# Attention in steps of two pairs of heads, with one q and block-diagonal states

## The chip, the cores and the metric

The kernel runs on one core of one Trainium2 chip. A core has five engines that work side by side, each with an instruction queue of its own: TensorE (PE in the profile, with its weight loads as PEld), VectorE (DVE), ScalarE (ACT), GpSimd (POOL) and SyncE (SP), and sixteen DMA engines that the queues of SP, ACT and POOL share. The engines wait for each other by semaphores. The metric is the time of one run in microseconds (us), lower is better.

## The reference

Three computations follow each other, in float32.

```python
# 1: gated linear attention: B, H, S, D = 4, 8, 768, 48
f = 1.0 / (1.0 + np.exp(-f_logit))
for t in range(S):
    state = f[:, :, t, :, None] * state + np.einsum('bhd,bhe->bhde', k[:, :, t], v[:, :, t])
    y[:, :, t] = np.einsum('bhd,bhde->bhe', q[:, :, t], state)
# 2: y as 3072 tokens of 384 features: x @ w_in (384 x 2048), leaky relu, @ w_out
# 3: each token goes to one of 8 experts (384 each, by the largest open gate logit),
#    then relu(x @ w1[e]) @ w2[e], 384 -> 1024 -> 384
```

## The kernel before, in words

**Precision.** The large products run as three float32r matmuls each: operands are split into a rounded part (hi) and a rest (lo), and hi*hi, lo*hi and hi*lo are added in PSUM (`three_products`, L1420 to L1422). Attention, the gates and the transposes are float32 matmuls, which the profile shows as two instructions each.

**Blocks and steps.** The 3072 tokens are 8 blocks of 384 (two a sequence); the 8 heads are 4 pairs. A pair's two heads lie at partitions 0 to 47 and 64 to 111 (HP = 112). Attention goes in chunks of 128 tokens, three a block, by the chunked form of the recurrence: q and k are scaled by running products of the gates (`logs` and `factors` on ACT, `cumulate` and `scale` on DVE). A step is one pair and one chunk, 12 a block; even blocks start a sequence, so their first chunk has no earlier state, and odd blocks end one, so their last chunk needs no new state and no keys. In a step PE computes

- `score` (L1365): k times q, one matmul of 256 columns. q is kept twice in the tile `qk`, once with the rows of one head and once with those of the other, the rest zero, so that one matmul over 112 rows gives both heads' scores beside each other;
- the keys turned to rows (L1371), copied to SBUF by ACT;
- then, one step later, `settle_step`: the update keys x values (L1385), the masked scores times values (L1392), and state times q (L1397), each a pair of column-split matmuls, one a head, into partitions 0 to 47 and 64 to 111. DVE masks the scores (`mask_scores`, L1053) and carries the state (`add_update`, `next_state`); ACT copies y out (`copy_y`).

`ship`, on ACT, then sends a pair's y through DMAs into the tile `xT`, features on partitions; ten DMAs a block. ACT rounds it (`split_x`: x_hi), DVE takes the rest (x_lo, L1087).

**The order** is written out in `schedule()`, which every engine follows. `opening()` holds block 0's attention and the preparation. After it come 128 slots, 16 a block: `up(t, j)`, nine matmuls of 384 columns into one of two PSUM banks `ps_h`, then ACT and DVE make the leaky relu (L889, L1092; the up after the next waits for it), then an attention step of a later block, the gate products of four slots in every fourth slot, and what `beside` lists (the gates' logs, sums, factors and scaling of coming pairs). Attention runs ahead: PACE = 14 slots for a block's attention, begun AHEAD = 1 slot earlier. The result g goes to DRAM by POOL's queue (`keep`).

**The opening's other work.** POOL loads w_in in four pieces and splits each into w_hi and w_lo in 16 parts (L709, L711), which the ups wait for. w_out is also loaded by rows in 16 tiles, turned by PE (`turn_out`, L1430, into a bank of `ps_heads`), copied by ACT and multiplied with w_gate (`gate_quarter`); 12 of the turns stand in the opening, 4 in the first slots. `warm` are matmuls without use that keep PE busy.

**Queues.** SP loads gates, q and k (`load_keys`), values and w_out tiles in one order; a load of q and k waits until the same pair's last step of the block before has been settled. Waits of one queue hold up all that stands behind them.

After the ups come the downs with the routing, and the eight experts; neither is changed but for the place of one routing tile.

Of the kernel before, what the change touches and what calls it, by code (L numbers as in the profile page):

```python
# [30 lines left out]
P = 128  # L31
# [19 lines left out]
STEPS = PAIRS * CB  # L51
# [17 lines left out]
WIN = 4  # L69
Y_SLOTS = 3  # L70
OUT_SLOT = 102
AHEAD = 1
IDLE_GATHER, IDLE_SPLIT = 38, 8
TURN_SLOTS = 5
TURNS = {3: 1, 4: 1, 5: 1, 6: 1, 7: 1, 8: 1, 9: 1, 10: 1, 11: 1}
LATE_TURNS = 4
# [5 lines left out]
def gated_attention_two_mlps(nc, qkf, v, w_in, w_out, w_gate, w1, w2, out):  # L82
# [4 lines left out]
    with ctx:  # L87
# [10 lines left out]
        qk = sb("qk", [P, PAIRS, 4, BLK])  # L98
# [8 lines left out]
        scores = sb("scores", [P, 2, 2, P])  # L107
        k_rows = sb("k_rows", [P, 2, HP])
        state = sb("state", [HP, PAIRS, 2, HD])
        state_sum = sb("state_sum", [HP, PAIRS, HD])  # L110
        y_pair = sb("y_pair", [P, Y_SLOTS, BLK])
# [76 lines left out]
        carve = carver(qk_flat[:, RAW_PAIRS * 2 * BLK:])  # L188
# [18 lines left out]
        y_area = ps_y[0:HP, 0:P]  # L207
        update_area = ps_u[0:HP, 0:HD]
        key_area = ps_k[:, 0:HP]
        score_area = ps_heads[:, 0, 0:2 * P].rearrange("p (h n) -> p h n", h=2)  # L210
        turn_area = ps_heads[:, 1, 0:DM]
# [16 lines left out]
        halves_zeroed = sem("halves_zeroed")  # L228
        consts = sem("consts")
        const_steps = sem("const_steps")  # L230
        w_hi_done = sem("w_hi_done")
        w_lo_done = sem("w_lo_done")
# [91 lines left out]
        def attention_step(n):  # L324

            t, i = divmod(n, STEPS)
            group, r = divmod(i, 2 * CB)
            return t, 2 * group + r % 2, r // 2

        def keys_before(n):  # L330

            t, i = divmod(n, STEPS)
            return sum(STEPS if u % 2 == 0 else STEPS - PAIRS for u in range(t)) + \
                sum(1 for u in range(t * STEPS, n) if has_keys(u))
# [6 lines left out]
        def previous_step(n):  # L341

            t, hp, cb = attention_step(n)
            if cb > 0:
                return n - 2
            return next(u for u in range((t - 1) * STEPS, t * STEPS) if attention_step(u)[1:] == (hp, CB - 1))

        def last_step(m):

            t, hp = divmod(m, PAIRS)  # L350
            return next(u for u in range(t * STEPS, (t + 1) * STEPS) if attention_step(u)[1:] == (hp, CB - 1))

        def settle(n):
            yield "settle", n
            t, hp, cb = attention_step(n)
            if cb == CB - 1:
                yield "ship", t, hp

        def opening():
# [9 lines left out]
            for m in (2, 3):  # L369
                yield "logs", m  # L370
            beside = {0: [("cumulate", 2)], 1: [("factors", 2), ("cumulate", 3)], 2: [("scale", 2), ("factors", 3)],
                      3: [("scale", 3)]}
            f = 0
            yield "warm", WARM_FIRST
            for n in range(STEPS):
                yield "score", n
                if n > 0:
                    yield from settle(n - 1)
                for what in beside.get(n, ()):
                    yield what  # L380
                for _ in range(TURNS.get(n, 0)):
                    yield "turn_out", f
                    if f % 4 == 0 and f > 0:
                        yield "gate_out", f // 4 - 1
                    f += 1
                yield "warm", WARM_STEP
            yield from settle(STEPS - 1)
            while f < FT - LATE_TURNS:
                yield "turn_out", f
                f += 1  # L390
            yield "gate_out", FT // 4 - 2
            yield "logs", 4
            yield "cumulate", 4
            yield "split", 0, 0
            yield "split", 0, 1
            yield "logs", 5
            yield "cumulate", 5
            yield "split", 0, 2
            yield "factors", 4
            yield "scale", 4  # L400

        def schedule():
# [7 lines left out]
            first = {n // (2 * CB): slot for slot, ns in at.items() for n in ns if n % (2 * CB) == 0}  # L410
            beside = {}
            for m in range(6, NB * PAIRS):
                start = first[m // 2] - (4 if m % 2 else 8) if m > 7 else m - 5
                for i, what in enumerate(("logs", "cumulate", "factors", "scale")):
                    beside.setdefault(start + i, []).append((what, m))
            waiting = None
            for slot in range(NB * FT):
# [5 lines left out]
                if slot == 0:  # L423
                    yield "factors", 5
                    yield "scale", 5
                if slot < LATE_TURNS:
                    yield "turn_out", FT - LATE_TURNS + slot
                if slot == LATE_TURNS:
                    yield "gate_out", FT // 4 - 1
                    yield "turn_gates", 0  # L430
                if slot % FT == GATE_LAG and slot > FT:
                    yield "join", slot // FT - 1
                for n in at.get(slot, ()):
                    yield "score", n
                    if waiting is not None:
                        yield from settle(waiting)
                    waiting = n
                if slot not in at and waiting is not None and waiting == ALL_STEPS - 1:
                    yield from settle(waiting)
                    waiting = None  # L440
                if slot >= GATE_LAG and (slot - GATE_LAG) % 4 == 3:
                    yield "gate", *divmod((slot - GATE_LAG) // 4, FT // 4)
# [7 lines left out]
        for what, *a in schedule():  # L450
            if what == "settle" and has_keys(a[0]):
                n = a[0]
                t, hp, cb = attention_step(n)
                if t % 2 == 0 and cb == 0:
                    update_read[keys_before(n)] = (state_ready, len(state_before) + 1)
                else:
                    sum_after[n] = len(sum_after) + 1
                    update_read[keys_before(n)] = (sum_ready, sum_after[n])
                if cb < CB - 1:
                    state_before[n + 2] = len(state_before) + 1  # L460
            elif what == "score":
                t, hp, cb = attention_step(a[0])
# [65 lines left out]
        def gates_at(m, h):  # L528

            return qk[64 * h:64 * h + HD, m % PAIRS, 3, :]  # L530
# [15 lines left out]
        def _(sp):  # L546
# [9 lines left out]
            def load_keys(m):  # L556
# [8 lines left out]
                for h in range(2):  # L565
                    sp.dma_start(qk[64 * h:64 * h + HD, hp, h:3:2 - h, :], src[h][:, 0:2, at]).then_inc(qk_in[hp], 16)
# [7 lines left out]
            def load_out_tile(f):  # L574

                reached(sp, out_turned, f - WIN + 1)
                sp.dma_start(out_slots[f % WIN], w_out[f * P:(f + 1) * P, :]).then_inc(out_tile_in[f % WIN], 16)

# [12 lines left out]
            for f in range(9):  # L591
                load_out_tile(f)
            for m in (4, 5):
                load_gates(m)
            for m in (4, 5):
                load_keys(m)
                load_values(m)
            for f in range(9, 13):
                load_out_tile(f)
            for m in (6, 7):  # L600
                load_gates(m)
            for f in range(13, FT):
                load_out_tile(f)
            for m in (6, 7):
                load_keys(m)
                load_values(m)
            for m in range(2 * PAIRS, 3 * PAIRS):
                load_gates(m)
            for m in range(2 * PAIRS, NB * PAIRS):
                load_keys(m)  # L610
                load_values(m)
                if m + PAIRS < NB * PAIRS:
                    load_gates(m + PAIRS)
# [57 lines left out]
        def _(pool):  # L671

            nc.gpsimd.memset(qk[32:64, 2:4, 3], 0.0).then_inc(gates_zeroed[1], 1)
# [11 lines left out]
            pool.wait_ge(consts, 7)  # L685
            nc.gpsimd.memset(qk[32:64, 2:4, 0:3], 0.0).then_inc(zeroed[1], 1)
# [1014 lines left out]
```

## Time and profile before

| | |
|---|---|
| median of 3 runs | 898.58 us (895.99 to 899.0) |
| the profiled execution | 898.55 us, its span 896.8 us |
| PE busy | 851.1 us, 95% of the span |
| DVE, ACT, POOL busy | 491.8, 372.5, 227.4 us |
| mean granted TensorE clock | 0.982 of full speed |
| DMA | 123.69 MB, mean 138 GB/s |

The span reaches from the first to the last instruction. The matmuls' ends in the profile are modelled and overlap, so a PE that is busy is not PE at its peak; the distance between the starts of two groups says what the first one costs. Full speed of the clock is 2.4 GHz, and the chip also grants half of it, 1.2 GHz.

### The profile page before, as it was taken

How to read it: one execution, taken by the hardware profiler on the slowest of the kernel's cores; microseconds unless marked ns; L12 is line 12 of the kernel's file. 1: busy time of each engine (PE TensorE's matmuls, PEld its weight loads, DVE VectorE, ACT ScalarE, POOL GpSimd, SP SyncE). 2: the span in 40 equal slices, each digit the busy share in tenths (PEclk: the TensorE clock that was granted, in tenths of full speed). 3: DMA queues.
4: the chain of work that ended last, by engine and by line, in shares of the span. 5: the costliest groups of instructions: out<-in, count | busy, mean ns of one | idle time of the engine just before them, and what ended most of it. 6: DMA issues, size and time to landing. Idle time of an engine off the chain costs nothing.

```text
span 896.8 us, 16824 instructions
## 1 busy us (share of the span) xinstructions
PE 851.1 (95%) x6389; PEld 755.3 (84%) x6389; DVE 491.8 (55%) x1270; ACT 372.5 (42%) x826; POOL 227.4 (25%) x226
## 2 busy tenths in 40 slices
PE   6879999999999999999999999999899999999995
PEld 4667777777777787888988898989899999999995
DVE  8256667665665664544788888888512222222120
ACT  5354555454544543443323433323223454444431
POOL 5810000000000000120000000000005777777741
PEclk9969999999999999999999999999899999999998
DMA  7833444443434423664454444434314454455510
GB/s 216 229 119 114 137 141 123 138 137 119 138 120 145 140 89 110 227 212 126 135 173 117 148 146 130 132 96 127 97 57 144 144 185 163 145 171 179 163 58 26
DMA packets 59976, 123.69 MB, mean 138 GB/s; under 512 B 8336, under 2 KB 37392, under 8 KB 59904
## 3 DMA queue, kind: packets, MB, share of 16 engines
q1 hardware_dynamic: 44928, 75.82, 29.5%
q0 software_dynamic: 10368, 41.89, 13.0%
q10 hardware_dynamic: 4608, 5.02, 2.0%
q8 instruction: 46, 0.75, 0.4%
q14 instruction: 26, 0.21, 0.1%
HBM read 83.37 MB, written 34.60 MB: 132 GB/s over the span
## 4 chain that ended last, share of the span: by engine, by line
PE 78%; DVE 11%; DMA 3%; ACT 2%; ACTq 2%; issue 2%; SPq 1%; POOL 0%; DVEq 0%; POOLq 0%
PE ps_h L1420 14%; PE ps_h L1422 12%; PE ps_h L1421 12%; PE ps_heads L1365 4%; PE ps_heads L1420 3%; PE ps_heads L1422 3%; PE ps_heads L1421 3%; PE ps_gate L1469 2%; PE ps_u L1420 2%; DVE g_lo L1112 2%; PE ps_gate L1420 2%; PE ps_u L1422 2%; PE ps_u L1421 2%; PE ps_y L1392 2%; PE ps_gate L1422 2%
## 5 line engine op out<-in xcount | busy, mean ns | idle before, releaser
L1420 PE MATMUL ps_h<-x_hi,w_hi 128*128 128x384 f32 x576 | 206.9, 359 | 9.2 <-DVE x_lo L1087 8.7
L1421 PE MATMUL ps_h<-x_lo,w_hi 128*128 128x384 f32 x576 | 194.5, 338 | 0.0
L1422 PE MATMUL ps_h<-x_hi,w_lo 128*128 128x384 f32 x576 | 194.4, 337 | 0.0
L1420 PEld LDWEIGHTS ps_h<-x_hi,w_hi 128*128 128x128 f32 x576 | 108.9, 189 | 42.1 <-issue 26.0
L1092 DVE TENSOR_TENSOR w_raw<-ps_h,w_raw 128x384 f32<-128x384 f32 x128 | 71.2, 556 | 122.0 <-ACT w_raw L889 121.7
L918 ACT ACTIVATE g_hi<-qk 128x384 fp32r<-128x384 f32 x128 | 67.1, 525 | 166.7 <-PE ps_h L1422 90.7
L717 POOL DMA_DIRECT2D g_kept<-w_raw x64 | 34.7, 542 | 330.4 <-DVE w_raw L1092 330.4
L889 ACT ACTIVATE w_raw<-ps_h 128x384 f32<-128x384 f32 x128 | 62.5, 488 | 117.0 <-PE ps_h L1422 116.8
L1421 PEld LDWEIGHTS ps_h<-x_lo,w_hi 128*128 128x128 f32 x576 | 109.2, 190 | 0.0
L1422 PEld LDWEIGHTS ps_h<-x_hi,w_lo 128*128 128x128 f32 x576 | 109.1, 189 | 0.0
L763 POOL TENSOR_TENSOR w_lo<-w_raw,w_hi 128x1536 fp32r<-128x1536 f32 x28 | 97.9, 3510 | 38.2 <-ACT w_hi L962 38.0
L1344 DVE SCALAR_TENSOR_TENSOR g_lo<-ps_h,g_hi 128x384 fp32r<-128x384 f32 x64 | 35.6, 557 | 120.9 <-ACT g_hi L976 120.9
L1112 DVE TENSOR_TENSOR g_lo<-qk,g_hi 128x384 fp32r<-128x384 f32 x128 | 69.9, 557 | 27.8 <-ACT g_hi L918 24.7
L1420 PE MATMUL ps_heads<-w_hi,g_hi 128*128 128x384 f32 x192 | 68.0, 354 | 3.8 <-DVE g_lo L1112 3.8
L540 POOL DMA_DIRECT2D x_rows<-cum_rel x21 | 11.2, 541 | 216.3 <-ACT cum_rel L926 216.3
L1422 PE MATMUL ps_heads<-w_hi,g_lo 128*128 128x384 f32 x192 | 64.9, 338 | 0.0
L1421 PE MATMUL ps_heads<-w_lo,g_hi 128*128 128x384 f32 x192 | 64.9, 338 | 0.0
L1365 PE MATMUL ps_heads<-qk 112*128 112x256 f32 x192 | 58.8, 387 | 2.3 <-DVE scores L1053 2.1
L976 ACT ACTIVATE g_hi<-ps_h 128x384 fp32r<-128x384 f32 x64 | 31.4, 491 | 63.3 <-PE ps_h L1422 63.3
L962 ACT ACTIVATE w_hi<-w_raw 128x1536 fp32r<-128x1536 f32 x32 | 47.4, 1482 | 12.5 <-DMA w_raw<-w 12.5
L1420 PE MATMUL ps_h<-w_hi,g_hi 128*128 128x384 f32 x128 | 46.4, 363 | 0.1
L1053 DVE TENSOR_TENSOR scores<-ps_heads,causal 128x256 f32<-128x256 f32 x96 | 39.8, 415 | 9.7 <-PE ps_heads L1365 9.7
(218 smaller groups left out, 1696.9 us busy)
## 6 DMA issues: line engine op xcount, KB each, us to landing
g_kept<-w_raw POOLq DMA_DIRECT2D x64, 384.0 KB, 2.9
qk<-g_kept SPq DMA_DIRECT2D x64, 384.0 KB, 3.2
w_raw<-w SPq DMA_DIRECT2D x32, 768.0 KB, 4.6
qk<-qkf SPq DMA_DIRECT2D x64, 144.0 KB, 2.9
vals<-v SPq DMA_DIRECT2D x32, 144.0 KB, 3.7
qk<-qkf SPq DMA_DIRECT2D x60, 72.0 KB, 2.3
x_rows<-cum_rel POOLq DMA_DIRECT2D x21, 192.0 KB, 4.2
xT<-y_pair ACTq DMA_DIRECT2D x48, 72.0 KB, 3.5
```

The source lines that it names most:

```text
L763: nc.gpsimd.tensor_tensor(place(w_lo, q), w_raw[:, n % 2].rearrange("p (k f) -> p k f", k=tiles), place(w_hi, q).bitcast(F32), ALU.subtrac ...
L889: nc.scalar.activation(g_full[:, j % RING, :], ps_h[j % 2][:, 0:BLK], ACT.Copy, scale=0.01)\
L918: nc.scalar.activation(g_hi[:, n % GB, :], g_raw[:, slot, n % 2 * BLK:(n % 2 + 1) * BLK], ACT.Copy)\
L962: nc.scalar.activation(place(w_hi, q), w_raw[:, n % 2].rearrange("p (k f) -> p k f", k=tiles), ACT.Copy).then_inc(ew_hi_done, 1)
L1053: nc.vector.tensor_tensor(scores[:, n % 2], score_area, causal[:].unsqueeze(1).to_broadcast([P, 2, P]), ALU.mult)\
L1092: nc.vector.tensor_tensor(g_full[:, j % RING, :], ps_h[j % 2][:, 0:BLK], g_full[:, j % RING, :], ALU.max).then_inc(g_ready, 1)
L1112: nc.vector.tensor_tensor(g_lo[:, n % GB, :], g_raw[:, (n // 2 + 2) % RAW_PAIRS, n % 2 * BLK:(n % 2 + 1) * BLK], g_hi[:, n % GB, :].bitcas ...
L1344: nc.vector.scalar_tensor_tensor(out=g_lo[:, f % GB, :], in0=ps_h[f % 2][:, 0:CAP], scalar=0.0, in1=g_hi[:, f % GB, :].bitcast(F32), op0=A ...
L1365: nc.tensor.matmul(score_area, qk[0:HP, hp, 2, chunk], qk[0:HP, hp, 0:2, chunk], start=True, stop=True)\
L1420: nc.tensor.matmul(to, a_hi, b_hi, start=start, stop=False)
L1421: nc.tensor.matmul(to, a_hi, b_lo, start=False, stop=False)
L1422: last = nc.tensor.matmul(to, a_lo, b_hi, start=False, stop=stop)
```

## The change

- A step is now two pairs and one chunk (`STEPS` = 6 a block). A *visit* in a slot is `keys(n)`, `carry(n-1)`, `score(n)` and `settle(n-1)`.
- q is kept once. The score of each head is a matmul of its own over the 48 rows of that head (row halves), each head into its own PSUM bank.
- A pair's two states lie block-diagonally (48 x 48 twice in 112 x 112, the rest zero), so that one matmul a pair gives state times q for both heads, ahead of the scores on values.
- DVE's and ACT's instructions of a step take both pairs at once (mask 128x512, key copy 128x224, y copy 112x256).
- `ship` moves from ACT's queue to SP's, between SP's loads. After the ships of two pairs come the next block's loads of two pairs.
- The turns of w_out go through the two `ps_h` banks in the opening (10 of 16) and through `ps_heads` in slots 1, 3 and 5 (6 of 16); the first stands ahead of visit 1.
- ACT rounds parts 2 to 7 of w_in beside visits 3 to 5 (`round_in`); POOL waits for it there.
- AHEAD is 2, block 1's visits stand in slots 0, 2, ... 10; the gates stand beside a visit where one is near; x is split in a new order at the end of the opening; some clears are shorter.

The core of the diff (new lines of `order`, PE, DVE, SP and ACT):

```diff
+        def visit(n, before):
+            yield "keys", n
+            if before is not None:
+                yield "carry", before
+            yield "score", n
+            if before is not None:
+                yield from settle(before)
...
-                at.setdefault(i + 1 if t == 1 else (t - 1) * PACE - AHEAD + i * PACE // STEPS, []).append(n)
+                at[i * 2 if t == 1 else (t - 1) * PACE - AHEAD + i * PACE // STEPS] = n
...
+            def carry(n):
+                g = attention_step(n)[1]
+                if has_state(n):
+                    pe.wait_ge(state_ready, state_before[n])
+                    reached(pe, y_copied, n)
+                    for i in range(2):
+                        nc.tensor.matmul(y_area[:, i, :], state[:, 2 * g + i].rearrange("p h e -> p (h e)")[:, 0:HP],
+                                         qk[0:HP, 2 * g + i, 0, chunk_of(n)], start=i == 0, stop=False)
...
-                nc.tensor.matmul(score_area, qk[0:HP, hp, 2, chunk], qk[0:HP, hp, 0:2, chunk], start=True, stop=True)\
-                    .then_inc(scores_done, 1)
+                for i in range(2):
+                    for h in range(2):
+                        rows = slice(64 * h, 64 * h + HD)
+                        last = nc.tensor.matmul(score_area[:, h, i, :], qk[rows, 2 * g + i, 1, chunk_of(n)],
+                                                qk[rows, 2 * g + i, 0, chunk_of(n)], start=True, stop=True)
+                last.then_inc(scores_done, 1)
...
-                q = qk[0:HP, hp, 0:2, :]
-                nc.vector.tensor_tensor(q, q, log_f[0:HP, m % 2, :].unsqueeze(1).to_broadcast([HP, 2, BLK]), ALU.mult)\
-                    .then_inc(q_scaled, 1)
+                q = qk[0:HP, hp, 0, :]
+                nc.vector.tensor_tensor(q, q, log_f[0:HP, m % 2, :], ALU.mult).then_inc(q_scaled, 1)
...
+            for m in range(PAIRS, NB * PAIRS):
+                ship(*divmod(m, PAIRS))
+                if m % 2 == 1:
+                    for later in (m + PAIRS - 1, m + PAIRS):
+                        if later < NB * PAIRS:
+                            load_keys(later)
+                            load_values(later)
+                        if later + PAIRS < NB * PAIRS:
+                            load_gates(later + PAIRS)
...
+            def round_in(j):
+                g = j // 4
+                raw = w_raw[:, g % 2].rearrange("p (k f) -> p k f", k=KT)[:, :, j % 4 * P:(j % 4 + 1) * P]
+                act.wait_ge(wraw_in[g % 2], 16 * (g // 2 + 1))
+                nc.scalar.activation(w_hi[:, 0, :].rearrange("p (k f) -> p k f", k=KT)[:, :, j * P:(j + 1) * P], raw,
+                                     ACT.Copy).then_inc(w_hi_rounded, 1)
...
+                if j in ROUNDED_AHEAD:
+                    pool.wait_ge(w_hi_rounded, j - ROUNDED_AHEAD.start + 1)
```

## Rows read from the trace of the kernel before

**Rows 1.** Busy us (and instructions) of each engine by stage, clock, DMA share, GB/s.

```profile
0.00:54.00 54.00, 35.55 (x345) 26.78 (x345) 31.59 (x71) 25.80 (x67) 34.01 (x51) 0.91 0.80 220
54.00:416.00 362.00, 354.51 (x2627) 287.41 (x2631) 220.76 (x549) 174.93 (x466) 37.27 (x78) 0.99 0.43 136
416.00:897.00 481.00, 461.05 (x3422) 441.11 (x3414) 239.44 (x651) 171.77 (x293) 156.08 (x97) 0.98 0.43 130
```

**Rows 2.** Groups of PE's instructions, 54 to 416: count, busy us, mean ns.

```profile
L1365 PE MATMUL ps_heads<-qk 112*128 112x256 f32 x168 | 51.3, 386 | 1.4 <-DVE scores L1053 1.3
```

**Rows 3.** Timeline of PE: a full step between two ups; a step without keys.

```profile
256.70 0.33 PE L1422 MATMUL ps_h<-x_hi,w_lo 128*128 128x384 f32 x1
256.87 0.60 PE L1365 MATMUL ps_heads<-qk 112*128 112x256 f32 x2
257.30 0.26 PE L1371 MATMUL ps_k<-ident,qk 112*128 112x112 f32 x1
257.49 0.29 PE L1385 MATMUL ps_u<-vals,k_rows 128*48 128x48 f32 x4
257.61 0.39 PE L1392 MATMUL ps_y<-scores,vals 128*48 128x128 f32 x4
257.83 0.39 PE L1397 MATMUL ps_y<-qk,state 112*48 112x128 f32 x4
258.15 0.44 PE L1420 MATMUL ps_h<-x_hi,w_hi 128*128 128x384 f32 x1
258.43 0.34 PE L1421 MATMUL ps_h<-x_lo,w_hi 128*128 128x384 f32 x1
...
267.12 0.59 PE L1365 MATMUL ps_heads<-qk 112*128 112x256 f32 x2
...
268.22 0.45 PE L1420 MATMUL ps_h<-x_hi,w_hi 128*128 128x384 f32 x1
```

**Rows 4.** Waits of PE, 54 to 416: us in total, times, longest.

```profile
PE ps_h L1420 <- DVE x_lo L1087: 8.7, 5, 4.4
```

**Rows 5.** The longest wait at a block border, and the stretch around it.

```profile
204.93 0.44 PE L1420 MATMUL ps_h<-x_hi,w_hi 128*128 128x384 f32 x1 [2.04 <-DVE x_lo L1087]
...
200.00:210.00 10.00, 7.96 (x51) 6.50 (x50) 5.07 (x12) 4.90 (x13) 0.54 (x1) 0.83 0.38 113
```

**Rows 6.** Timeline of ACT ahead of that wait.

```profile
201.49 1.17 ACTq L870 DMA_DIRECT2D xT<-y_pair  x2
```

**Rows 7.** Groups of DVE's instructions, 54 to 416.

```profile
L1092 DVE TENSOR_TENSOR w_raw<-ps_h,w_raw 128x384 f32<-128x384 f32 x128 | 71.2, 556 | 122.0 <-ACT w_raw L889 121.7
L1053 DVE TENSOR_TENSOR scores<-ps_heads,causal 128x256 f32<-128x256 f32 x84 | 34.8, 414 | 0.0
```

**Rows 8.** DMA issues, 54 to 400: KB each, median us to landing; SP's timeline.

```profile
qk<-qkf SPq DMA_DIRECT2D x48, 144.0 KB, 2.9
...
xT<-y_pair ACTq DMA_DIRECT2D x42, 72.0 KB, 3.4
...
179.97 0.80 SPq L566 DMA_DIRECT2D qk<-qkf  x2
```

**Rows 9.** The chain that ended last, in the opening: start, us, what.

```profile
11.51 8.68 DMA out_tile<-w_out
...
51.71 0.88 DVE cum_rel L1022
...
53.43 0.48 DVE x_lo L1087
...
53.96 0.69 PE ps_h L1420
```

**Rows 10.** Timeline of the opening: the last y, and POOL's last pieces.

```profile
41.79 1.17 ACTq L870 DMA_DIRECT2D xT<-y_pair  x2
...
45.48 0.99 POOL L711 TENSOR_TENSOR w_lo<-w_raw,w_hi 128x384 fp32r<-128x384 f32 x1
...
47.00 0.99 POOL L711 TENSOR_TENSOR w_lo<-w_raw,w_hi 128x384 fp32r<-128x384 f32 x1
```

**Rows 11.** DMA issues of the whole run.

```profile
out_tile<-w_out SPq DMA_DIRECT2D x12, 192.0 KB, 5.6
```

More of the change, by code:

```diff
@@ L50 @@
 CB = BLK // P
-STEPS = PAIRS * CB
+GROUPS = PAIRS // 2
+STEPS = GROUPS * CB
 ALL_STEPS = BATCHES * BLOCKS * STEPS
@@ L326, in attention_step, with pairs_of @@
             t, i = divmod(n, STEPS)
[L327 to L334, printed above, removed]
+            return (t, *divmod(i, CB))
+        def pairs_of(n):
+            g = attention_step(n)[1]
+            return slice(2 * g, 2 * g + 2)
         def has_keys(n):
@@ L415, in schedule @@
                     beside.setdefault(start + i, []).append((what, m))
+            gates = {}
+            for i in range(NB * FT // 4 - 1):
+                early = max(4 * i + GATE_LAG + 3, GATE_FIRST)
+                beside_visit = [slot for slot in range(early, 4 * i + 8) if slot in at]
+                gates[(beside_visit or [early])[0]] = i
             waiting = None
@@ L422, in schedule @@
                 yield "up", t, j
[L423 to L427, printed above, removed]
+                if slot < LATE_TURNS and slot % 2 == 1:
+                    for f in range(2):
+                        yield "turn_out", FT - LATE_TURNS + slot - 1 + f, at[slot - 1] + 1
+                if slot == 2:
+                    yield "gate_out", 2
                 if slot == LATE_TURNS:
-                    yield "gate_out", FT // 4 - 1
-                    yield "turn_gates", 0
-                if slot % FT == GATE_LAG and slot > FT:
+                    yield "gate_out", 3
+                if slot % FT == GATE_LAG + 2 and slot > FT:
                     yield "join", slot // FT - 1
[L433 to L438, printed above, removed]
+                if slot in at:
+                    yield from visit(at[slot], waiting)
+                    waiting = at[slot]
+                elif waiting == ALL_STEPS - 1:
+                    yield "carry", waiting
                     yield from settle(waiting)
                     waiting = None
-                if slot >= GATE_LAG and (slot - GATE_LAG) % 4 == 3:
-                    yield "gate", *divmod((slot - GATE_LAG) // 4, FT // 4)
+                if slot in gates:
+                    yield "gate", *divmod(gates[slot], FT // 4)
+                if slot == LATE_TURNS:
+                    yield "turn_gates", 0
                 yield from beside.get(slot, ())
@@ L594, in _ @@
                 load_gates(m)
+            for f in range(WIN, WIN + 3):
+                load_out_tile(f)
+            for hp in range(2):
+                ship(0, hp)
             for m in (4, 5):
@@ L937, in _ @@
                     factors(*a)
-                elif what == "score" and has_keys(*a):
+                elif what == "keys" and has_keys(*a):
                     copy_keys(*a)
@@ L941, in _ @@
                     copy_y(*a)
-                elif what == "ship":
-                    ship(*a)
+                elif what == "round_in":
+                    round_in(*a)
                 elif what == "split":
@@ L1479, in join_rows @@
                 last.then_inc(joined, 1)
+            turned_late = 0
             for what, *a in schedule():
-                if what == "score":
-                    score(*a)
+                if what == "keys":
+                    turn_keys(*a)
+                elif what == "carry":
+                    carry(*a)
+                elif what == "score":
+                    score(*a, turned_late)
                 elif what == "settle":
```

305 lines of the change are left out of this document (159 added, 146 removed).

## The prediction

> **What bounds the kernel now.** I read the busy time by stage first. The span has three parts: an opening of 54 us, a stage of 362 us in which the 128 ups and the attention steps of blocks 1 to 7 share TensorE, and 481 us of downs and experts that the change does not enter [rows 1]. In the middle stage PE is busy 354.5 of 362 us, DVE 221, ACT 175: PE's own work is the time there, and only what takes work off PE, or makes it wait, counts. Next, PE's list for this stage: the 168 score instructions are the 84 steps of seven blocks, at two instructions a matmul [rows 2]; 68 of the steps have keys and an update by the schedule, the last chunk of an odd block none. The timeline then gives the price of a step as the distance between starts, since the ends overlap [rows 3]: score 0.43, keys 0.19, update 0.12, scores on values 0.22, state on q 0.32, in all 1.28 us from 256.87 to 258.15. Two things in it are not products. The state group takes 0.32 where the like group before it takes 0.22: 0.10 us to leave the column-split form. And the first matmul of the next up takes 0.28 where the others take 0.17: another 0.11. A step costs 1.39 us with that. A step without keys is 1.10 (267.12 to 268.22), 1.21 with the entry of the up.
>
> The waits come last: PE stands 8.7 us for x_lo, 4.4 of them before the first up, so 4.3 at block borders [rows 4]; the longest, 2.04 us, is followed by a clock of 0.83 over 10 us [rows 5], which is 3.4 us at 1.2 GHz for 2.4, a loss of 1.7. Before it ACT stands 1.17 us issuing two of y's DMAs, with the rounding of x queued behind [rows 6].
>
> **The change, part by part.** The sum is made against the profiled execution, 898.55 us (span 896.8 and 1.75 around it); the median of the runs is 898.58, so no shift is needed.
>
> *PE's work in the middle stage.* Before: 84 steps, of which 56 are full (1.39), 16 have no keys and update (1.21), and 12, the first chunks of even blocks, have no state (1.39 less one 0.22, 1.17): 77.8 + 19.4 + 14.0 = 111.2 us. After: 42 visits of two pairs. Keys are two transposes, 0.37. The state, block-diagonal, is one matmul a pair with all 112 columns and 128 columns of q: half of the 0.43 that 256 columns take, so 0.43 for two pairs, as much as two column-split groups before. Updates and scores on values stay two column-split groups each, 0.24 and 0.44. The score falls from one matmul of 256 columns, half of whose q was zero, to two matmuls of 128 columns on 48 rows each; for two pairs four of 0.213. No row shows two row halves at work together. From below: they overlap fully, as the two column halves do (L1392: two matmuls of 128 columns in 0.22, where one takes 0.213), 0.43 for four. From above: they run one after the other, 0.85, what two steps pay now. I take 0.43, since the column halves are the nearest row, and add 0.11 for one more change of form in a visit, at the price of the entry of the up. A full visit is then 0.37 + 0.43 + 0.43 + 0.24 + 0.44 + 0.11 + 0.10 + 0.11 = 2.23; without keys 1.62; without state 1.80. With 28, 8 and 6 of them: 62.4 + 13.0 + 10.8 = 86.2 us. **Term A: -25.0 us.** With no overlap 18.1 us (42 x 0.43) are lost of it, -6.9; with no price for the third form it is -29.6.
>
> The Trainium skill, "TensorEngine Tiling (Array Packing)", Key Properties, says that changing the tiling form, not just the tile, drains TensorE. It speaks against this visit, which passes through three forms where a step passed through two. The trace agrees that a change costs, 0.10 to 0.11 us [rows 3]; if both sides of the row-split group paid that, A would be 42 x 0.11 = 4.6 us smaller. The same page's Gotcha 1 says that row tiles write different banks; the change gives each head its own bank, so nothing there forbids the overlap.
>
> *DVE and ACT.* The mask grows to 128x512: by 0.414 for 256 and 0.556 for 384 columns [rows 7] some 0.70 us an instruction, half as many; q's scaling loses half of its columns; two sums and two states become one of each. All less in total, and DVE has 141 us free. In one slot it is a longer burst: mask 0.70, sum and state 0.7, a scan with its subtraction 1.7, then the leaky relu 0.56, 3.7 us, against about 4 us from the middle of a visit until the second up after it needs that relu. I cost it at nothing; if the cover is gone it is a few tenths in some ten slots, which the range holds.
>
> *Block borders.* y's DMAs (ten a block) leave ACT, so the rounding of x no longer stands behind them, and the last y of a block settles one slot earlier. SP issues a DMA in 0.40 us (0.80 for two [rows 8]), five for two pairs in 2.0, landing takes 3.4: x is whole 6 us after the visit, with three to five slots (6 to 12 us) of ups in hand. Of the 4.3 us I take **-3 (B)**; bounds -4.3 and, if SP is late at every border, +4.
>
> *What queues behind on SP.* A ship now stands ahead of the next block's q and k. They are asked for after the copy of y (0.4), five issues (2.0) and their own two (0.8), and land 2.9 later [rows 8]: 6.1 us after the visit. DVE's scaling of them stands two slots later: two ups (3.2), a visit up to its mask and update (2.8): it is reached at 6.0. Before, it stood four slots after the request. Behind it wait leaky relus and with them the second next up, which has about 0.7 us of slack. I take 0.25 us for 13 groups, **+3 (C)**; bounds 0 and 26 (2 us each).
>
> *Opening.* The first up starts at 53.96, behind DVE's x_lo, which stood behind two cumulates [rows 9]; new order: the splits of x go first. The first w_out tile lands at 20.2 [rows 9]; the DMA engines are at 0.80 of their time over the whole opening [rows 1], so I leave it at 20. Then five times a visit (2.2) and, before and behind it, three transposes and two warming matmuls (0.9, at 0.19 each as a key transpose), 15.5 in all; a quarter of the gates 0.7 (three rounds of 0.22), about 2 us (a guess from DVE's queue) of waiting for the scaling of pairs 2 and 3, the last carry and settle 0.9: attention ends near 39.5, against the last issue of y at 41.79 [rows 10]. SP then issues five ships (2.0), four gate loads (1.6) and the tenth w_out tile; a tile takes 5.6 us to land in the median [rows 11], so its turn, its copy and the last split of x on ACT and DVE (four operations of 0.5) end near 51. **D: -3.5**; bounds -9 (tile at once) and +3. GpSimd's w_lo (1.5 us a piece, rounding included [rows 10]) waits for ACT's rounding of pieces 2 to 7 beside visits 3 to 5, near 30 us; the first leaky relu wants 12 pieces, near 47 after the third load; just in time.
>
> *Two more late turns*: six transposes at the 0.19 of a key transpose [rows 3], **E: +1.1**. Gates move beside visits, where most already are: 0. The clears, the new places of the routing's tiles and two slots of PACE: hidden under loads or ups, 0.
>
> Sum: -25.0 - 3 + 3 - 3.5 + 1.1 = -27.4; 898.55 - 27.4 = 871.2, **871 us**.
>
> **Rivals.** (1) *The row halves don't overlap*: A is -6.9, 871 + 18.1 = **889**. For: no row shows it; against: column halves overlap, and each half has its own rows and bank. (2) *Late q and k, the slower side*: at each of 13 groups DVE stands 2 us at the scaling, PE 2 us at the up behind it, and the clock falls as after the wait at 204.93, 1.7 more [rows 5]: 13 x 3.7 = 48 in place of 3, **916**. It decides from 30.4 / 13 = 2.3 us a group on, that is, when q and k land some 2 us later than worked out. For: the slack shrinks from four slots to two; against: the median landing is 2.9. (3) *The opening grows*: GpSimd's pieces or the tenth tile come late and the first up starts at 59; -3.5 turns into +5, **880**. For: pieces 2 to 7 now wait for ACT behind visits; against: GpSimd had all sixteen pieces by 48 before [rows 10]. (4) *It doesn't do what it says*: visits gain nothing, because waits inside them replace the work; within 0.3% of 898.6.
>
> **Numbers.** Forecast 0.66 (own range 862 to 879), rival 1 0.16, rival 3 0.09, rival 2 0.06, rival 4 0.03. A difference under 0.3% (2.7 us) can't be told from none here. Faster: 0.66 + 0.16 + 0.09 = 0.91; same 0.03; slower 0.06. The range 860 to 890 takes in rivals 1 and 3 and the low bounds of B, C and D together with A at -25; outside are rivals 2 and 4 and what is lower still.
>
> **What would show it.** A: score groups of 48 rows with about 0.43 us from first start to the next group, visits of 2.2 us; 0.85 is rival 1. B: x_lo waits at borders under 1.3 us in sum. C: DVE waits before the scaling, and PE waits on the leaky relu, 3 us in sum. D: first up near 50. Downs and experts still take 481 us. The prediction is wrong if visits take over 2.7 us, or PE's idle time in the middle stage grows.

## The result and the profile after

The kernel after takes 891.12 us (median of 10 runs, 887.02 to 893.56), the kernel before 899.54 beside it (895.71 to 903.17): a ratio of 0.990, with an interval of 0.988 to 0.992. It is faster by 8.4 us; forecast were 27.4, and 891 lies just outside the range of 860 to 890. The profiled execution took 891.65 us, 6.9 less than that of before, at a mean clock of 0.974.

The first view is the busy time by stage of the kernel after, cut at the first up and at the last matmul of the ups (columns as in [rows 1]).

```profile
0.00:54.77 54.77, 33.96 (x319) 28.44 (x319) 32.50 (x57) 25.42 (x62) 29.77 (x44) 0.82 0.73 201
54.77:400.81 346.04, 332.96 (x2667) 285.38 (x2668) 205.70 (x439) 161.87 (x387) 37.47 (x78) 0.99 0.45 143
400.81:889.90 489.09, 469.30 (x3433) 448.95 (x3432) 241.04 (x654) 172.69 (x295) 156.63 (x98) 0.98 0.42 129
```

Cut in the same way, before has 53.96, 359.59 and 483.25. So the opening gives back 0.8, the middle gains 13.6 where 23.9 were forecast (-25 - 3 + 3 + 1.1), and the part behind the ups, where nothing was expected, is 5.8 longer. PE's busy time in the middle falls to 333 of 346: it now stands 13 us in that stage, where it stood 7.5 [rows 1], and that growth is one of the two signs by which the prediction called itself wrong.

A visit is what it was forecast to be. This is PE's timeline of the kernel after, one full visit up to the next up, in answer to [rows 3].

```profile
64.01 0.41 PE L1408 MATMUL ps_k<-ident,qk 112*128 112x112 f32 x2
64.25 0.60 PE L1418 MATMUL ps_y<-qk,state 112*112 112x128 f32 x4
64.79 0.71 PE L1432 MATMUL ps_heads<-qk 48*128 48x128 f32 x8
65.43 0.38 PE L1450 MATMUL ps_u<-vals,k_rows 128*48 128x48 f32 x8
65.65 0.61 PE L1458 MATMUL ps_y<-scores,vals 128*48 128x128 f32 x8
66.19 0.44 PE L1483 MATMUL ps_h<-x_hi,w_hi 128*128 128x384 f32 x1
66.47 0.34 PE L1484 MATMUL ps_h<-x_lo,w_hi 128*128 128x384 f32 x1
```

From start to start: keys 0.24, state on q 0.54, score 0.64, update 0.22, scores on values 0.54; 2.18 in all, and the up's first matmul takes 0.28, 0.11 more than the others. 2.29 against the 2.23 of term A. This visit's keys take longer than most: in the median of the 20 visits from 60 to 400 us that hold all five groups the keys take 0.19, the other groups the same as here, in all 2.12, and 2.23 with the entry of the up.

The waits say what is new (the kernel after, 54 to 401: us in total, times, longest).

```profile
PE ps_k L1408 <- DVE qk L1090: 7.1, 11, 1.3
PE ps_h L1483 <- DVE x_lo L1126: 6.7, 4, 2.4
...
DVE qk L1087 <- DMA qk<-qkf: 21.8, 12, 4.1
```

The first row answers to nothing in before: 11 visits stand at their first product because DVE has not yet scaled k. The second is the row of [rows 4]; less the first up's 2.4 it holds 4.3 us at the borders, as before. The third is DVE's own, at the loads of q and k.

Here is one place of the first row, in the timeline of the kernel after, PE and DVE together.

```profile
118.61 0.56 DVE L1131 TENSOR_TENSOR w_raw<-ps_h,w_raw 128x384 f32<-128x384 f32 x1 [1.09 <-ACT w_raw L934]
...
119.08 0.55 DVE L1087 TENSOR_TENSOR qk<-qk,log_f 112x384 f32<-112x384 f32 x1
...
119.22 0.33 PE L1485 MATMUL ps_h<-x_hi,w_lo 128*128 128x384 f32 x1
119.55 0.55 DVE L1090 TENSOR_TENSOR qk<-qk,cum_rel 112x384 f32<-112x384 f32 x1
...
120.15 0.41 PE L1408 MATMUL ps_k<-ident,qk 112*128 112x112 f32 x2 [0.60 <-DVE qk L1090]
```

DVE is free from 117.52 to 118.61 and has nothing that it may do: its order puts the leaky relu of the last up (118.61) ahead of the scaling, and that relu waits for ACT, which takes the up's result at 118.10. The scaling of q and k then ends at 120.1. No DMA is in it. The up in between began its last matmul at 119.22; these start 0.17 apart, so the visit could have begun at 119.39, and 0.76 us are lost, more than the 0.60 shown, since the modelled end of the matmul (0.33) covers part of the gap.

The second view of the borders: DVE and PE in the timeline of the kernel after, at the border near 109.

```profile
107.65 0.56 DVE L1087 TENSOR_TENSOR qk<-qk,log_f 112x384 f32<-112x384 f32 x1 [1.56 <-DMA qk<-qkf]
...
108.59 0.55 DVE L1126 TENSOR_TENSOR x_lo<-xT,x_hi 128x384 fp32r<-128x384 f32 x1
...
109.20 0.44 PE L1483 MATMUL ps_h<-x_hi,w_hi 128*128 128x384 f32 x1 [2.25 <-DVE x_lo L1126]
```

x_lo now stands behind a scaling that waits for q and k, which SP asked for after the ships of y. That is not the whole wait: PE stood from 106.95 on, and ACT's rounding of the same piece (x_hi) itself began only at 106.60, after waiting 1.54 us for y's DMAs. The window behind it shows a clock of 0.83, as after the wait of [rows 5]:

```profile
110.00:120.00 10.00, 9.55 (x63) 8.59 (x62) 5.44 (x12) 4.49 (x11) 0.99 (x2) 0.83 0.25 95
```

The end of the opening, from the chain that ended last in the kernel after (start, us, what), answers to [rows 9]:

```profile
35.14 2.64 DVE cum_rel L1072
...
42.03 0.52 SPq L614
...
45.12 0.58 SPq L576
...
46.79 0.42 SPq L576
...
47.26 3.97 DMA out_tile<-w_out
...
51.27 0.56 PE ps_h L1495 x3
...
54.77 0.69 PE ps_h L1483
```

GpSimd's splitting of w_in stands beside that chain: its last w_lo ends at 55.6 here and at 48.0 before. This is the timeline of the kernel after, DVE and POOL.

```profile
35.14 2.63 DVE L1072 TENSOR_TENSOR cum_rel<-cum_rel 112x384 f32<-112x384 f32 x1
35.38 1.97 POOL L763 TENSOR_TENSOR w_lo<-w_raw,w_hi 128x384 fp32r<-128x384 f32 x2
...
52.53 1.00 POOL L763 TENSOR_TENSOR w_lo<-w_raw,w_hi 128x384 fp32r<-128x384 f32 x1
52.79 1.92 DVE L1126 TENSOR_TENSOR x_lo<-xT,x_hi 128x384 fp32r<-128x384 f32 x2 [5.27 <-ACT x_hi L924]
```

From 35 to 55.5 us DVE starts eight such operations of 384 columns, all beside a w_lo of GpSimd, and they take 0.85 to 2.63 us each; the five from 22 to 29 us, with GpSimd idle, take 0.55 to 0.56.

Last, what no term of the prediction held. In the experts, 107 matmuls of 384 columns follow each other without a gap; their first and last start are, in the timeline of PE, before:

```profile
802.25 0.33 PE L1421 MATMUL ps_h<-x_lo,w_hi 128*128 128x384 f32 x1
...
820.62 0.34 PE L1422 MATMUL ps_u<-w_hi,g_lo 128*128 128x384 f32 x1
```

and after:

```profile
794.29 0.33 PE L1484 MATMUL ps_h<-x_lo,w_hi 128*128 128x384 f32 x1
...
812.95 0.34 PE L1485 MATMUL ps_u<-w_hi,g_lo 128*128 128x384 f32 x1
```

That is 106 distances in 18.37 us, 173.3 ns each, and in 18.66, 176.0 ns, with the same instructions. The mean distance of all such neighbours is 174.7, 174.3 and 173.5 ns in ups, downs and experts of before, and 176.0, 176.3 and 175.9 of after.

### The profile page after: what moved, and what is told of

Its sections match the earlier page's. It is cut to its first block, busy times and chain, and to the rows that moved or that the text cites. A ratio compares the mean times of both kernels' runs of the same rounds, so it can differ in the third digit from the quotient of the medians.

```text
span 889.9 us, 16543 instructions
## 1 busy us (share of the span) xinstructions
PE 836.2 (94%) x6417; PEld 762.8 (86%) x6417; DVE 479.2 (54%) x1148; ACT 360.0 (40%) x744; POOL 223.9 (25%) x219
## 4 chain that ended last, share of the span: by engine, by line
PE 71%; DVE 15%; DMA 5%; SPq 3%; issue 3%; ACT 2%; POOL 0%; DVEq 0%; ACTq 0%; POOLq 0%
PE ps_h L1483 12%; PE ps_h L1485 11%; PE ps_h L1484 11%; PE ps_heads L1483 3%; PE ps_heads L1484 3%; PE ps_heads L1485 3%; PE ps_heads L1432 3%; DVE g_lo L1151 2%; DMA qk<-qkf 2%; PE ps_gate L1534 2%; PE ps_u L1483 2%; PE ps_gate L1483 2%; PE ps_u L1485 2%; PE ps_u L1484 2%; PE ps_gate L1484 2%
## 5 line engine op out<-in xcount | busy, mean ns | idle before, releaser
L1483 PE MATMUL ps_h<-x_hi,w_hi 128*128 128x384 f32 x576 | 204.0, 354 | 7.6 <-DVE x_lo L1126 6.7
L1094 DVE TENSOR_TENSOR scores<-ps_heads,causal 128x512 f32<-128x512 f32 x48 | 33.1, 689 | 27.1 <-PE ps_heads L1432 27.0
L1483 PE MATMUL ps_gate<-w_hi,g_hi 128*128 128x384 f32 x128 | 44.9, 350 | 0.0
```

What stands on the lines that cost most here:

```text
L1094: nc.vector.tensor_tensor(scores[:, n % 2], score_area, causal[:].unsqueeze(1).unsqueeze(1).to_broadcast([P, 2, 2, P]), ALU.mult)\
L1483: nc.tensor.matmul(to, a_hi, b_hi, start=start, stop=False)
```

## The experiments

Ratios are against runs of the kernel before on the same chip: 899.69 us for the first four experiments (19 runs), 900.80 for the next four (7), 900.61 for the last four (7).

**Is the slower matmul the kernel's or the chip's?** The two kernels again, side by side, and the kernel after with xT and the tiles behind it moved. With q narrowed and the tiles of a step widened, x_hi and x_lo, g_hi and g_lo, the operands of these matmuls, lie 384 bytes lower in SBUF than before; w_hi and w_lo lie where they were.

> The kernel before once more, for a profile on the chip on which the other kernels of this group run. In the two traces the float32r matmuls of 384 columns start 173.6 ns apart before and 175.8 ns after, in the ups, the downs and the experts alike; 3456 of them make 7.6 us. Theory CHIP (the two traces come from two chips, or one chip at two times): here the distance is that of the kernel after on the same chip, within 0.4 ns. Theory PLACE (the change moved the operands x_hi, x_lo, g_hi and g_lo by 384 bytes in SBUF): here it is 173.6, and the kernel after on this chip has 175.8.

> The kernel after once more, as the base of this group. Theory PLACE: 175.8 ns between float32r matmuls, 2.2 ns more than the kernel before has on this chip; the time is 0.988 to 0.992 of the kernel before. Theory CHIP: the same distance as the kernel before has here; the ratio is the same, since the comparison was always made on one chip, and the missing microseconds have to be found in waits alone.

```diff
         y_pair = sb("y_pair", [P, PAIRS, BLK])
+        sb("shift", [P, 96])
         xT = sb("xT", [P, 2, KT, BLK])
```

> The kernel after with 384 bytes left empty ahead of xT, so that xT, x_hi, x_lo, g_hi, g_lo, turned and gate_out lie at the addresses that they had in the kernel before. Theory PLACE: the distance of float32r matmuls falls from 175.8 to 173.6 ns and the time by 7 us against the kernel after, to some 0.982 of the kernel before. Theory CHIP: distance and time as in the kernel after, within 2 us.

On one chip the kernel before has 174.6, 174.3 and 173.6 ns (901.85 us) and the kernel after 176.0, 176.1 and 175.8 (891.91, ratio 0.991, 0.988 to 0.994): it is the kernel's. With an unused tile of 384 bytes ahead of xT they fall to 174.0, 174.3 and 173.5, and the time to 886.59 (ratio 0.984, 0.977 to 0.991), 5.3 us less. The part behind the ups takes 483.3 us, 487.6 in the kernel after beside it; the middle stays at 347, with 17 us from 50 to 390 at half clock where the kernel after has 10. The same stretch of the experts, in PE's timeline of this run, takes 18.37 us again:

```profile
790.58 0.33 PE L1485 MATMUL ps_h<-x_lo,w_hi 128*128 128x384 f32 x1
...
808.95 0.34 PE L1486 MATMUL ps_u<-w_hi,g_lo 128*128 128x384 f32 x1
```

**Why 0.64 for the score?** The order of its four matmuls, one head after the other instead of in turns:

```diff
-                for i in range(2):
-                    for h in range(2):
+                for h in range(2):
+                    for i in range(2):
```

> The kernel after with the four score matmuls of a visit in another order: both pairs of one head, then both pairs of the other (before: the heads in turn). Theory STAGGER (a matmul is two instructions; instructions start in order, each as soon as its own half of the rows is free, so neighbours of two halves overlap by one instruction): the group takes 0.85 us instead of 0.64, since one half now works through four instructions ahead of the other, and the time grows by 42 x 0.2 = 8 to 9 us. Theory FORM (the 0.64 is 0.43 of fully overlapped work and 0.21 of two changes of form): the order of the four is free, 0.64 and the same time. Theory SERIAL (no overlap at all): the same time as well, but then 0.85 in both orders, which the trace of the kernel after already speaks against.

891.92 us (0.991, 0.987 to 0.994). The group takes as long as ever; PE's timeline of this run:

```profile
304.49 0.72 PE L1432 MATMUL ps_heads<-qk 48*128 48x128 f32 x8
305.14 0.39 PE L1450 MATMUL ps_u<-vals,k_rows 128*48 128x48 f32 x8
```

0.65 is neither 0.85, four matmuls after each other, nor 0.43. The starts of the eight instructions, which the view merges into one line, settle it. In the kernel after they come in twos, 7 ns apart, at 0, 0.21, 0.33 and 0.44 us (medians of 41 visits), and the update starts at 0.65; by head they are 13 ns apart at the same times. So the row halves overlap in either order, two instructions together taking 0.11, and the 0.21 above 0.43 are 0.10 behind the first start and 0.10 behind the last.

**What is the wait for k: the plan, or late loads?** The second pair's gates one slot earlier; and, against it, SP loading q, k and values ahead of the ships, in the old places.

```diff
-                start = first[m // 2] - (4 if m % 2 else 8) if m > 7 else m - 5
+                start = first[m // 2] - (5 if m % 2 else 8) if m > 7 else m - 5
```

> The kernel after with the logs, sums, factors and scaling of the second pair of each group one slot earlier (five slots ahead of the group's first visit, not four; the scaling then ends two slots ahead). In the kernel after PE waits 7.0 us in eleven to thirteen places, nearly all of 0.53 to 0.60 us, for k_scaled at the first visit of a group. Theory PLAN: this wait is the second pair's scaling, which DVE begins only after the leaky relu of the slot before, 2.15 us after that up, while the next up takes 1.57; here it goes, and the time falls by 6 us against the kernel after (0.993 of it), more where the clock is spared. Theory LATE (the wait is q and k that land late behind the ships on SP): the scaling waits for the same landing, and the time stays within 2 us.

```diff
             for m in range(PAIRS, NB * PAIRS):
+                if m % 2 == 0 and m + PAIRS < NB * PAIRS:
+                    for later in (m + PAIRS, m + PAIRS + 1):
+                        load_keys(later)
+                        load_values(later)
                 ship(*divmod(m, PAIRS))
                 if m % 2 == 1:
                     for later in (m + PAIRS - 1, m + PAIRS):
-                        if later < NB * PAIRS:
-                            load_keys(later)
-                            load_values(later)
```

> The kernel after with SP's order changed: the loads of the next block's q, k and v for two pairs stand ahead of the ships of those pairs, the gate loads behind them. In the kernel after DVE waits 21.8 us in 12 places for q and k, up to 4.1 us. Theory LATE: q and k land 2.5 us earlier, DVE's waits for them fall under 6 us, and with them the x_lo waits at the first two block borders (2.25 and 1.48 us) and PE's waits for k_scaled; the time falls by 5 to 9 us. Theory PLAN: DVE's waits fall too, but PE's eleven waits for k_scaled stay; only the border waits fall, 2 to 3 us, if the later ships don't bring them back.

The plan. One slot earlier gives 877.92 us (ratio 0.974, 0.970 to 0.978), 13 less than the kernel after; about twice what was expected. PE's list of waits (54 to 401) has no k in it any more:

```profile
PE ps_h L1483 <- DVE x_lo L1126: 7.4, 5, 2.8
...
DVE qk L1087 <- DMA qk<-qkf: 23.0, 12, 4.0
```

while DVE waits for the loads as long as ever. With the loads first it is the other way round:

```profile
PE ps_h L1484 <- DVE x_lo L1127: 7.4, 4, 4.3
PE ps_k L1409 <- DVE qk L1091: 6.6, 11, 1.1
```

DVE's wait for q and k is gone from the list, PE's wait for k is not, and the time is 890.35 (0.987, 0.983 to 0.991). The late loads were real, but having them first gave back only 1 to 2 us.

**The opening.** The tenth w_out tile ahead of the last ships and four loads of gates:

```diff
+            for f in range(WIN + 5, FT - LATE_TURNS):
+                load_out_tile(f)
             for hp in (2, 3):
                 ship(0, hp)
             for m in (6, 7):
                 load_gates(m)
-            for f in range(WIN + 5, FT - LATE_TURNS):
-                load_out_tile(f)
```

> The kernel after with the load of the tenth w_out tile ahead of the last two ships and of four gate loads in SP's order of the opening. In the kernel after that load is issued at 46.8, behind five ships and four gate loads, lands at 51.2, and its turn stands ahead of the last splits of x on ACT. Theory QUEUE: the tile lands near 47, the first up starts near 51 instead of 54.7, and the time falls by 3 to 4 us. Theory DMA (the DMA engines are full in the opening, so an earlier request only moves the wait): the first up stays within 1 us of 54.7.

889.12 us (0.986, 0.982 to 0.990); the first up starts at 52.8 in place of 54.6 to 54.8. Some 2 us, not 3.5.

**Do they add up?** The last three edits together:

> The three edits together: the second pair's work a slot earlier, q and k loaded ahead of the ships, the tenth tile ahead of the last ships. If theories PLAN and QUEUE hold, and LATE for the borders: -6, -2.5 and -3.5, some 12 us below the kernel after, 880, first up near 51 and under 4 us of PE's waits in the middle stage. If the waits only move (the ships land later and x_lo is late at the borders), 884 to 888.

877.85 us (0.976, 0.971 to 0.980), no better than the plan alone. The first up starts at 53.86 here, 54.00 with the plan alone, so the 2 us of the tile are gone; the longest wait for x_lo at a border is 4.3 us as with the loads first: with the loads ahead of them, the ships, and so x, are later. Why the gains don't add is not shown beyond that; all border waits together (4.9 us) are no longer than with the plan alone (5.7).

**Plan and place together:**

> The second pair's work a slot earlier (as in the fifth run) and x_hi, x_lo, g_hi, g_lo back at their addresses of the kernel before (as in the third). Theory PLACE and theory PLAN are two terms that add: 877.9 less 5 to 7, 871 to 873 us, with 174 ns between float32r matmuls: the time that was predicted for the change. If the place only matters where waits hide it, 876 to 878.

879.09 us (0.975, 0.971 to 0.979) where the sum of the two gains is near 872. The part behind the ups did gain, from 488.6 to 483.8; the middle lost 4.3 us, from 335.7 to 340.0. Its windows show where (the last but two columns are PE's clock):

```profile
60.00:70.00 10.00, 10.00 (x84) 9.02 (x84) 3.55 (x8) 4.25 (x10) 0.59 (x1) 0.77 0.39 125
110.00:120.00 10.00, 8.84 (x59) 8.08 (x60) 6.17 (x15) 2.69 (x8) 0.76 (x2) 0.83 0.31 99
160.00:170.00 10.00, 10.00 (x66) 8.76 (x64) 4.28 (x9) 5.02 (x13) 0.54 (x1) 0.83 0.29 102
```

All three are at 1.00 in the run with the plan alone. From 50 to 390 us 20.5 us are at half clock here, 6.8 there. Two of them follow waits for x_lo (in PE's timeline of the run with both edits):

```profile
111.16 0.45 PE L1484 MATMUL ps_h<-x_hi,w_hi 128*128 128x384 f32 x1 [2.55 <-DVE x_lo L1127]
...
158.58 0.45 PE L1484 MATMUL ps_h<-x_hi,w_hi 128*128 128x384 f32 x1 [1.78 <-DVE x_lo L1127]
```

But the run with the plan alone had waits of 2.78 and 1.48 at these borders with the clock at 1.00 behind both, so the wait's length alone doesn't decide.

**All that helped, and the first pair one slot later**, so that its scaling stands behind the loads of q and k and no longer ahead of x_lo:

```diff
+        sb("shift", [P, 96])
...
-                start = first[m // 2] - (4 if m % 2 else 8) if m > 7 else m - 5
+                start = first[m // 2] - (5 if m % 2 else 7) if m > 7 else m - 5
...
+            for f in range(WIN + 5, FT - LATE_TURNS):
+                load_out_tile(f)
             for hp in (2, 3):
...
-            for f in range(WIN + 5, FT - LATE_TURNS):
-                load_out_tile(f)
```

> As the ninth run, and the first pair's work one slot later (seven slots ahead instead of eight, so that the scaling comes three slots after q and k are asked for, not two), and the tenth w_out tile loaded ahead of the last ships. DVE's waits for q and k (23 us in 12 places in the fifth run) fall under 8, the x_lo waits at the first two block borders (2.78 and 1.48 us in the fifth run) go, the first up starts near 53: 867 to 870 us. If the borders wait for the ships themselves, 871 to 873 as the ninth run.

869.94 us (four runs, 869.64 to 871.25; ratio 0.967, 0.964 to 0.970): faster than both kernels. By stage:

```profile
0.00:52.03 52.03, 32.76 (x319) 27.39 (x319) 30.55 (x57) 25.36 (x62) 26.52 (x40) 0.85 0.73 198
52.03:384.76 332.73, 326.91 (x2667) 282.86 (x2668) 203.33 (x439) 160.87 (x387) 40.89 (x82) 0.99 0.47 151
384.76:867.90 483.14, 463.32 (x3433) 442.77 (x3432) 240.81 (x654) 172.79 (x295) 156.62 (x98) 0.98 0.43 131
```

The opening is 2.7 us under that of the kernel after, the middle 13.3, the rest 5.9; from 50 to 390, 6.8 us are at half clock, all of them before 60. The time came as expected, and so did DVE's waits; the waits at the borders did not go. The waits of this run (54 to 401), and its timeline of ACT, DVE and PE at the first border:

```profile
PE ps_h L1484 <- DVE x_lo L1127: 4.9, 4, 2.2
...
DVE qk L1088 <- DMA qk<-qkf: 0.9, 1, 0.9
...
103.93 0.51 ACT L925 ACTIVATE x_hi<-xT 128x384 fp32r<-128x384 f32 x1
...
104.47 0.56 DVE L1127 TENSOR_TENSOR x_lo<-xT,x_hi 128x384 fp32r<-128x384 f32 x1 [1.45 <-ACT x_hi L925]
...
105.08 0.44 PE L1484 MATMUL ps_h<-x_hi,w_hi 128*128 128x384 f32 x1 [2.24 <-DVE x_lo L1127]
```

With no load in the way, x_lo now waits for x_hi, which stands on ACT behind two operations on the gates (102.97 to 104.02).

**Which places are slow?** The run with the plan alone, with tiles moved by 128 and by 256 bytes (`[P, 32]` and `[P, 64]` in place of 96).

> As the ninth run with 128 bytes of empty space in place of 384, for the distance of float32r matmuls alone: x_hi, x_lo, g_hi and g_lo then lie 384 bytes past a multiple of 512; in the kernel before 128 (174 ns), in the kernel after 256 (176 ns), while w_hi and w_lo lie at 128 in all. Theory SAME (the two operands of a matmul must lie at the same remainder of 512): 176 ns or more. Theory ODD (256 is a bad remainder by itself, odd multiples of 128 are good): 174.

> As the ninth run with 256 bytes of empty space: x_hi, x_lo, g_hi and g_lo lie at a multiple of 512. Theory SAME: 176 ns or more, as they differ from the weights' 128. Theory ODD: 176, an even multiple of 128. If a multiple of 512 is the best place whatever the other operand: 174 or less.

With 128 bytes 174.0, 174.2 and 173.6 ns (879.65 us, one run), with 256 bytes 176.1, 176.3 and 175.8 (878.16, one run). x_hi begins at 1482 times 128 bytes in the kernel after; 1483 and 1485 are quick, 1482 and 1484 slow, and 1485 was its place in the kernel before. Odd multiples of 128 bytes are the quick ones here, with w_hi and w_lo at odd multiples all along. The whole times of these two runs don't show it: the one with 128 bytes spent 13.7 us of 50 to 390 at half clock, that with 256 bytes 6.8, as the plan alone. Behind the ups it shows once the clock is taken out: less half of its time at half clock, that part takes 475.2 to 476.2 us in the six profiles with odd places and 478.4 to 480.5 in the eight with even ones.

## Why the prediction was wrong

The forecast of 27.4 us, set against the 6.9 between the two profiles, misses 20.5: 4.3 in the opening, 10.3 in the middle, 5.8 behind the ups.

**A was right in its sum.** A full visit takes 2.23 us in the median from its first start through the entry of the up, as forecast (2.29 in the one shown). With the plan mended and nothing else, the middle is 335.7, 24 us under the 359.6 of before, and that with the slower matmuls. Inside the visit the parts were wrong and cancelled: keys took 0.19 instead of 0.37, so that half of the 0.19 of one key transpose in [rows 3] was the change of form behind it; the state group 0.53 instead of 0.43, and the score 0.64 instead of 0.43 with 0.11. So both sides of the row-split group cost something. That the parts gave the forecast sum to the hundredth is luck. The Trainium skill, "TensorEngine Tiling (Array Packing)", Key Properties, has changes of the form drain TensorE; the 0.53 and the 0.64 agree. Rival 1 (889) came close to the time and was wrong in its mechanism: it needed 0.85 for the score group, and the rows show 0.64. DVE's mask takes 0.688 us where 0.70 was estimated, and hides.

**C failed: right place, wrong cause, priced too low.** The step that failed reads "DVE's scaling of them stands two slots later ... about 0.7 us of slack", with q and k landing late as the only danger and 3 us as the price. The loads do land late, 21.8 us of DVE's time, but DVE has the time: PE's waits on the leaky relu, where C looked for the cost, are 0.8 us. What PE waits for is the second pair's scaling, which the plan puts into the slot right ahead of the group's first visit. Before, the second pair's first step came a slot after the first pair's, and the same number 4 left that slot between; with two pairs a step both are wanted at once. I worked out the slack from the landing and never asked when the first visit of a group needs the *second* pair. Shown: one slot earlier removes the row and gives 13 us, loads ahead of the ships remove DVE's wait and give 1 to 2. Between the profiles of the kernel after and of that run the middle shrinks by 10.4: 8.8 are the eleven gaps, each counted from the start of the matmul ahead of it less its 0.176; 1.7 are the clock (from 50 to 390, 6.8 us at half clock instead of 10.2, half of it lost); 1.5 went back into waits at the borders (5.7 instead of 4.3); 1.4 I can't put down to rows.

**B failed.** The -3 came to 0: 4.3 us at the borders before and after. The issues of y's DMAs left ACT, as forecast, but the step that x is whole with three to five slots in hand failed: at the border near 109 y's DMAs landed only as PE ran dry, and x_lo then stood behind the scaling that waits for the late q and k (107.65 to 108.59). The late loads are the smaller part: in the run with all that helped DVE's waits for them are 0.9 us, and PE still stands 2.24 and 1.09 us at the first two borders, 2.78 and 1.48 with the plan alone.

**D failed**: +0.8 instead of -3.5. Against its steps: the last y is copied at 42.0 instead of 39.5, with a subtraction of 2.64 us in the chain that takes 0.56 with GpSimd idle; ships and gates on SP take 5.2 instead of 3.6; the tile lands in 4.0, better than the 5.6 of [rows 11]; and 3.5 us instead of 2 lie between its turn and the first up. What the prediction left out are DVE's operations beside GpSimd's w_lo: the subtraction and the last two x_lo take 3.0 us more than such operations do with GpSimd idle. That GpSimd is the cause is the reading of the timeline; no run moved its work. Moving the tile ahead gave 2 us, not the whole miss.

**"Downs and experts still take 481 us" failed**, by a term that I didn't have: where the operands lie. 2,304 of these matmuls behind the ups at 2.0 to 2.4 ns are 4.6 to 5.5 us, 1,152 in the ups at 1.3 ns 1.5. The second pair of profiles shows 2.2 more behind the ups where the first shows 5.8, of which 1.5 are the clock (18.7 us at half clock there instead of 15.7); moving the tiles gave back 5.3 in the time of runs.

**E**, 1.1 us, wasn't tried alone. Rival 2 didn't come: the waits for q and k are not passed on to PE as it had it, 2 us at each group. Rival 3 has its direction in part: the tile was late, and though no piece of GpSimd's stands in the chain of the opening's last 20 us, its pieces end 7.6 us later than before, beside the slow operations of DVE that do. That the mended kernel takes the forecast 871 is partly luck: it has A whole and the waits for k gone, but also D at -1.9 and no B.

Open are how far the clock's falls are caused by the border waits, why the three edits of the plan, the loads and the tile don't add up, and what the opening would take without GpSimd beside DVE.

## What to carry to other kernels

When steps are merged, go through every lead that a plan gives in slots and ask for each operand when the first consumer of the *merged* step wants it: the same offset can be a slot short for the half that used to come later. A wait that a trace shows on a helper engine is worth what the bound engine shows behind it, and a shown idle time behind a modelled matmul end can be too small (8.8 us lost where 7.1 are shown). After any change of tile sizes compare the distance of unchanged matmuls too: a moved tile can cost more than a queue.

## What the runs showed of the hardware

- Two float32r matmuls of 384 columns start 173.5 to 174.7 ns apart when their moving operands begin at odd multiples of 128 bytes of a partition, and 175.8 to 176.3 when at even ones (four places in twelve kernels, the weights at odd multiples in each). The run that only moved the tiles gained 5.3 us of 892. Whether it is the parity itself or how it stands to the weights' place wasn't tried.
- Matmuls on two halves of the rows, 48 each, into two PSUM banks do work at once: their instructions start 7 to 13 ns apart, and four matmuls of 128 columns take 0.64 us, 0.10 of it behind the first start and 0.10 behind the last for the changes of form; 0.85 would be one after the other.
- DVE's operations on two operands of 384 columns take 0.55 to 0.56 us with GpSimd idle and 0.85 to 2.63 beside GpSimd's subtractions of 384 columns (eight operations of the kernel after's opening).
- Waits of PE of 1.8 and 2.6 us were followed by stretches partly at 1.2 GHz (granted clock 0.83 over 10 us) in one run, and in another waits of 1.5 and 2.8 at the same borders were not. It can cost what an edit elsewhere gives: the middle is 4.3 us longer with plan and place together than with the plan alone, with 13.7 us more at half clock.
